# A leaky function split between ScalarE and VectorE in a fused attention and two-layer network

### Which function is being tuned?

```python
x = attention(q, k, v, mem_k, mem_v)          # 3072 tokens x 512
h = x @ w_in                                  # 512 -> 2048
g = np.maximum(h, 0.0) + alpha * np.minimum(h, 0.0)   # alpha: one value for each of 2048 columns
x = g @ w_out                                 # 2048 -> 512
h2 = x @ w_in2
out = (h2 * (1 / (1 + np.exp(-1.702 * h2)))) @ w_out2
```

### What was edited?

The min-and-multiply on VectorE goes. ScalarE writes max(-h, 0) into `g_raw`, and VectorE's one remaining operation computes h + (1 - alpha) times it. A small tile `alpha_rest` holds 1 - alpha, made once by VectorE ahead of the first tile. On ScalarE the new operation stands in each "up" step, behind the copies of turned heads and ahead of the copies to `g_hi`.

```diff
+        alpha_rest = at("alpha_rest", place["down_ring"], [P, FB])
...
+            def negative_part(t, f, first):
+                n = FB * t + f
+                act.wait_ge(h_ready, n + 1)
+                act.wait_ge(g_lo_done, n + 1)
+                act.activation(g_raw[:, f % 2, :], up_bank_first(f, first)[:, 0:TOK], ACT.Relu,
+                               scale=-1.0).then_inc(part_done, 1)
...
+                    if kind == "up":
+                        negative_part(t, f, first)
                     for b in range(FB):
                         if first and g_hi_at(b) == k:
                             split_g(t, b)
...
             def leaky(n, f, first):
 
-                dve.wait_ge(h_ready, n + 1)
-                dve.wait_ge(g_lo_done, n + 1)
-                h, g = up_bank_first(f, first)[:, 0:TOK], g_raw[:, f % 2, :]
-                dve.tensor_scalar(g, h, 0.0, alpha_sb[:, f:f + 1], ALU.min, ALU.mult).then_inc(part_done, 1)
                 dve.wait_ge(part_done, n + 1)
-                dve.scalar_tensor_tensor(out=g, in0=h, scalar=0.0, in1=g, op0=ALU.max,
-                                         op1=ALU.add).then_inc(g_done, 1)
+                g = g_raw[:, f % 2, :]
+                dve.scalar_tensor_tensor(out=g, in0=g, scalar=alpha_rest[:, f:f + 1], in1=up_bank_first(f, first)[:, 0:TOK],
+                                         op0=ALU.mult, op1=ALU.add).then_inc(g_done, 1)
...
             dve.wait_ge(alpha_loaded, DMA)
+            dve.tensor_scalar(alpha_rest[:, :], alpha_sb[:, :], -1.0, 1.0, ALU.mult, ALU.add).then_inc(rest_ready, 1)
+            dve.wait_ge(rest_ready, 1)
```

More of the change, by code:

```diff
@@ L240, in build @@
         x_hi_done, x_lo_done = sem("x_hi_done"), sem("x_lo_done")
+        rest_ready = sem("rest_ready")
         h_ready, part_done, g_done, g_hi_done, g_lo_done, g_used = (
```

### What does the profiler show before the change?

One profiled execution on the slowest core, in us unless ns is written; L12 is line 12 of the kernel. 1 busy time (PEld: TensorE's weight loads), 2 busy tenths in 40 slices (PEclk: granted clock), 3 DMA queues, 4 the chain that ended last, 5 costly groups with the idle time before them and its releaser, 6 DMA issues.

```text
span 1136.6 us, 18841 instructions
## 1 busy us (share of the span) xinstructions
PE 1121.4 (99%) x6615; PEld 1031.2 (91%) x6615; DVE 817.5 (72%) x1188; ACT 556.1 (49%) x1210; POOL 544.1 (48%) x435
## 2 busy tenths in 40 slices
PE   8899999999999999999999999999999999999997
PEld 7799999999999999999999998888888888888886
DVE  7787676676775775865764526569877788797678
ACT  7664565565564655554653325424434354245330
POOL 5793563654663654654644414336323354334234
PEclk9899999999999999999999999999999999999999
DMA  9341343553444444532426027666688666667455
GB/s 280 128 158 43 125 159 126 174 167 136 165 165 161 169 161 143 168 128 89 146 86 249 2 67 270 192 196 193 188 278 260 199 187 199 189 221 241 151 165 167
DMA packets 84878, 190.11 MB, mean 167 GB/s; under 512 B 5952, under 2 KB 11072, under 8 KB 84800
## 3 DMA queue, kind: packets, MB, share of 16 engines
q1 hardware_dynamic: 67648, 151.29, 42.0%
q10 hardware_dynamic: 17152, 37.75, 9.6%
HBM read 147.07 MB, written 41.94 MB: 166 GB/s over the span
## 4 chain that ended last, share of the span: by engine, by line
PE 94%; DVE 2%; ACT 1%; issue 1%; DMA 0%; POOL 0%; POOLq 0%; SPq 0%; DVEq 0%
PE p_y L1236 8%; PE p_y L1238 8%; PE p_y L1237 8%; PE p_h L1218 8%; PE p_h L1220 8%; PE p_h L1219 8%; PE p_y L1248 6%; PE p_y L1246 6%; PE p_y L1247 6%; PE p_h L1248 3%; PE p_h L1246 3%; PE p_h L1247 3%; PE p_score L1162 2%; PE p_turn L1179 2%; PE p_score L1248 2%; PE p_turn L1248 2%
## 5 line engine op out<-in xcount | busy, mean ns | idle before, releaser
L559 POOL TENSOR_TENSOR gs_lo<-hidden,gs_hi 128x1024 fp32r<-128x1024 f32 x60 | 154.5, 2579 | 273.8 <-ACT gs_hi L774 273.8
L480 POOL TENSOR_TENSOR g_lo<-g_raw,g_hi 128x384 fp32r<-128x384 f32 x112 | 122.5, 1094 | 224.6 <-ACT g_hi L648 224.5
L1236 PE MATMUL p_y<-g_hi,w_hi 128*128 128x384 f32 x512 | 177.0, 346 | 0.1
L1218 PE MATMUL p_h<-x_hi,w_hi 128*128 128x384 f32 x504 | 172.6, 342 | 0.0
L1238 PE MATMUL p_y<-g_hi,w_lo 128*128 128x384 f32 x512 | 172.1, 336 | 0.0
L1237 PE MATMUL p_y<-g_lo,w_hi 128*128 128x384 f32 x512 | 172.0, 336 | 0.0
L1220 PE MATMUL p_h<-x_hi,w_lo 128*128 128x384 f32 x504 | 168.7, 335 | 0.0
L1219 PE MATMUL p_h<-x_lo,w_hi 128*128 128x384 f32 x504 | 168.6, 334 | 0.0
L648 ACT ACTIVATE g_hi<-g_raw 128x384 fp32r<-128x384 f32 x128 | 67.2, 525 | 182.1 <-DVE g_raw L903 181.5
L901 DVE TENSOR_SCALAR g_raw<-p_h,alpha_sb 128x384 f32<-128x384 f32 x126 | 77.3, 613 | 76.9 <-PE p_h L1220 76.1
L1246 PE MATMUL p_y<-gs_hi,down_ring 128*128 128x512 f32 x336 | 130.9, 390 | 1.0 <-DVE rest L1022 1.0
(11 more groups left out here) (167 smaller groups left out, 2661.2 us busy)
## 6 DMA issues: line engine op xcount, KB each, us to landing
up_ring<-pairs SPq DMA_DIRECT2D x84, 512.0 KB, 3.7
down_ring<-pairs SPq DMA_DIRECT2D x84, 512.0 KB, 3.7
pairs<-pair_split ACTq DMA_DIRECT2D x16, 1024.0 KB, 5.0
qkv_raw<-qkv SPq DMA_DIRECT2D x28, 576.0 KB, 3.9
qkv_other<-qkv SPq DMA_DIRECT2D x28, 576.0 KB, 3.7
pairs<-pair_split ACTq DMA_DIRECT2D x16, 768.0 KB, 3.8
w_ring<-weights SPq DMA_DIRECT2D x16, 512.0 KB, 5.4
w_raw<-halves ACTq DMA_DIRECT2D x16, 512.0 KB, 5.7
```

The costliest lines, as they stand in the source:

```text
L480: pool.tensor_tensor(g_lo[:, f % GRING, :], g_raw[:, f % 2, :], g_hi[:, f % GRING, :], ALU.subtract).then_inc(g_lo_done, 1)
L559: pool.tensor_tensor(gs_lo[:, j], source, gs_hi[:, j], ALU.subtract).then_inc(gs_lo_pool, 1)
L1218: pe.matmul(o, w_hi[:, f, cols], x_hi[:, c, :], start=(c == 0), stop=False)
L1236: pe.matmul(o, w_hi[:, f, cols], g_hi[:, s, :], start=(f == 0), stop=False)
```

### How fast was the old version?

| what | value |
|---|---|
| median of 3 runs | 1141.03 us |
| profiled execution's own time | 1138.24 us |
| its span | 1136.6 us |
| PE busy | 1121.4 us (99%) |
| DVE busy | 817.5 us (72%) |
| ACT busy | 556.1 us (49%) |
| POOL busy | 544.1 us (48%) |
| PE busy from 200 to 400 us | 200.00 us |
| chain that ended last | PE 94%; DVE 2%; ACT 1%; issue 1% |

### What did the forecast say?

The prediction took TensorE, busy 99% of the span, as the bound. The first tile's delay was its only term: 1141.0 + 2.0 gives 1143.0 us, range 1140.4 to 1146.0 us.

### What happened to the run time?

New time over old: 1.0105, so slower.

| | us |
|---|---|
| changed kernel, median of 4 runs | 1152.41 (1149.54 to 1153.75) |
| kernel before, median of 4 runs beside it | 1140.05 (1138.86 to 1141.48) |
| ratio | 1.0105, 95% interval 1.008 to 1.0129 |
| profiled execution after: span, own time | 1151.0, 1152.64 |

The change makes the kernel 12.4 us slower; 1143.0 us was forecast, with 1146.0 us as the upper bound. The profiled execution lies 14.4 us above that of before, by the span (1151.0 against 1136.6 us).

The account below looks back on a forecast made before the run.

Parts of the forecast that it names:

- None of this reaches TensorE, so in the steady tiles I expect nothing: Steady tiles: ScalarE rises from 49% to about 55%, mostly in time it had waited; no gain or loss.
- The count of time from block to block: Hidden block's chain: 525 + 558 ns in place of 617 + 558; its bank is refilled two steps of about 2.1 us later.
- The first tile: ScalarE's negative parts and copies delay the softmax there, so the transpose and TensorE move by 2.0 us.
- the mask: First tile, ahead of the softmax: 47.3 us by plain addition, about 46.9 us with overlapping instructions, against 44.92 us.
- The durations: Each block: ScalarE's new operation 525 ns, sized by its other operation on this tile; VectorE's remaining operation 558 ns.
- The strongest way to slower: First tile: longer idle keeps TensorE's clock lower for longer, or a later head is late: 2 us more, 1145.3 us.

### Why was the prediction wrong?

The main cause: the change adds 34 instructions to ScalarE's loop over tiles 1 to 4 (217 to 251, with 209 to 241 ahead of it), and with that list ScalarE has to fetch instructions again at each way back to the loop's start (an edge; there are three). There it issues nothing for 3.3 us after the last copy of a tile. Because the change also makes the first step of each hidden block ScalarE's, TensorE now waits for that engine before the bank of the block is free to be filled again: 2.2 us at each of the three edges, and the product behind each wait runs at the lower level of the clock (granted clock 0.50), 1.6 to 1.8 us more. With the loop written out and nothing else changed, the kernel took 1139.68 us, 0.9999 of before; with the loop and the negative parts of blocks 0 to 8 kept and the body at 216 instructions, 1140.33 us, also 0.9999; the changed kernel took 1152.41 us.

Point by point:

- "None of this reaches TensorE, so in the steady tiles I expect nothing" is the step that failed: the three edges of the steady tiles cost 12.0 us. The count of time from block to block was right: inside a tile TensorE waited for nothing, before and after. But the sum was read from the middle of a tile and held for its edges too. At an edge the prediction needed one more row: ScalarE's first instruction of a tile behind its last of the tile before, and what its loop costs there. Before, that cost was hidden (at most 1.67 us, while VectorE did the block's first two operations alone); after, it was longer and on the path.
- The price of the edges: 3 x 2.2 = 6.6 us of waits, and 3 x about 1.7 = 5 us at the lower clock. Measured directly, from one tile's copies of y to the next tile's, it is 85.1 to 85.2 us at each edge, and 81.1 us before and with the loop written out: 12.0 us in all, of the 12.4 us between the medians. The two profiled spans differ by 14.4 us; the other 2.3 us of these lie ahead of the first edge (202.59 against 200.32 us), where the first tile's delay is.
- That the longer list brings the gap was shown on the kernel of before too: with only satisfied waits added to ScalarE's list, to 252 instructions in the body, 40 transfers of instructions, as in the changed kernel (25 before), and a gap of 3.72 us at the edge appeared, with no leaky work moved. The time then rose by 2.8 us only, since VectorE still freed the banks. Both halves are needed for 12 us: the fetch and the dependence on the engine that fetches.
- With VectorE's two operations of before put back for blocks 0 and 1 of tiles 1 to 7, the kernel took 1144.93 us. The gap of 3.4 us on ScalarE at the edges stayed, and TensorE no longer waited for a bank there, so in the changed kernel the bank is the way by which the gap reached it. What was left are 3.8 us of waits for the next heads' scores, behind further stops of ScalarE of 2.8 to 3.4 us inside the body, one of them in tile 1, ahead of any way back. Why ScalarE stops there in that kernel and not in the changed one is open.
- The first tile, which the prediction took for the whole effect, behaved as worked out: the mask was forecast at 46.9 us and came at 47.35 us (44.92 us before), and the transpose that TensorE waits for was 2.56 us later. Yet with the loop written out this delay did not show in the time (1139.68 us with it, 1139.33 us with VectorE's two operations of before in the first tile). In that trace it is there in full: the mask stands 41.3 us behind the first head's mask (7.55 to 48.88 us), against 39.0 us before (5.97 to 44.92 us). TensorE's stretch at the lower clock behind the transpose was shorter there, about 53.9 to 57.4 us, where it was about 49.8 to 56 us before; that gives some of it back. In the changed kernel's own trace it was as long as before, about 52.4 to 58.8 us, and the delay was still there at the first edge. Why the stretch differs between runs of the same first tile is open.
- The durations: the negative part took 483 ns (525 forecast), but VectorE's remaining operation took 612 ns (558 forecast). The pair is 1.10 us in place of 1.18 us, and none of that is on the path.
- The strongest way to slower that the prediction named, 1145.3 us by a lower clock after the first tile's longer idle (2 us more than 1143.0 us is 1145.0 us), was the wrong place for the right mechanism: in the first tile the stretch at the lower clock was no longer than before (6.4 against 6.2 us), and the lower clock did cost time at the loop's edges.

The Trainium skill, "Runtime: NRT & Kernel Launch", section "Instruction fetch mechanics", says that a taken branch to a page of instructions outside the engine's window forces a DMA fetch before execution goes on. The traces agree: five transfers in each iteration and 3.3 us without an instruction where the body has 251 instructions, no transfer and at most 1.7 us where it has 216 or 217. The same section of the Trainium skill gives a refill block as 16 KiB; the transfers of the queue that changed here are of 8 KB (0.08 MB in 10), and the measured size stands.

What stays open: how many instructions fit. The count ahead of the loop moved with the body's in the kernels that had no gap (209 with 216 or 217) and in those that had it (241 with 245, 251 or 252), so the runs don't tell the body's length from its position.

### What carries over to other kernels?

When an operation moves to another engine, look at that engine's loop edges and not only at its load: read the gap between its last instruction of an iteration and its first of the next, and ask who will wait for that first instruction now. Count the instructions that a change adds to a rolled loop, and compare the transfers of the instruction queue inside the loop before and after; if they appear and the engine issues nothing at the loop's start, write the loop out or shorten its body. (Transfers alone prove nothing: with the loop written out there were four between 201 and 370 us, and no stop.) And price a wait of TensorE with what follows it: here each wait of 2.2 us cost 4.0 us, because the next product ran at the lower clock, while behind waits of 1.0 to 1.5 us, with blocks 0 and 1 of the later tiles back on VectorE, the granted clock stayed at 1.00.

### What did the runs show of the hardware that I had not expected?

Satisfied waits that do no work changed the time: 35 instructions more in ScalarE's loop body and 32 more ahead of it made the instruction queue's transfers go from 25 to 40 and the kernel 0.21% slower (0.08 to 0.34%). And behind a wait of 2.26 us TensorE's granted clock read 0.72 from 208 to 214 us (1.00 there before), with matmuls at 0.32 us in place of 0.17 us.
